# Attention and two MLPs on one core: when loads are asked for, and which attention steps carry the MLP's first x, its scale and two chunks

## The diff under test

The loads are issued one step earlier in SyncE's program, each behind the wait that frees its buffer, and the store of aT goes between q and k. The x groups are split over steps 3 and 4, two each; the sum and root are in step 5, the reciprocal, refinement, scaling and splitting in step 6. Chunk 0 and chunk 1 are made in the middle of steps 6 and 7, where the scores of batches 8 and 9 would be. Some work is reordered within a step: the copy of pkT and `tp` before the transposes of a2, `front_pk` before `back_sub(b, 2)`, and `split_lo` behind the quotients.

```diff
@@ -348,7 +348,11 @@
     PK_BANK = 7
     X0_BANK = SS0_BANK = 1
     M0_BANKS = ([ps[3], ps[4]], [ps[5], ps[6]])
-    X0_AT, SUM0_AT, SCALE0_AT = B - 3, B - 2, B - 1
+
+    X0_AT = {B - 5: (0, 1), B - 4: (2, 3)}
+    SUM0_AT, SCALE0_AT = B - 3, B - 2
+
+    M0_AT = {B - 2: 0, B - 1: 1}
 
     q_in, k_in, v_in, v_in_rest, p_in = two("q_in"), two("k_in"), two("v_in"), two("v_in_rest"), two("p_in")
     ident_done = sem("ident_done")
@@ -399,22 +403,19 @@
             sp.dma_start(aTd[b, :, :, :], aT[b % 2][:, :, :]).then_inc(s.a_stored[b % 2], 16)
 
         def step(b, chunks=()):
-            if b + 1 < B:
-                if b >= 1:
-                    sp.wait_ge(s2_done, 2 * b)
-                load_q(b + 1)
             if b + 2 < B:
-                sp.wait_ge(p1_done, b + 1)
-                load_v(b + 2)
+                sp.wait_ge(s2_done, 2 * b + 2)
+                load_q(b + 2)
+            if b >= 1:
+                store_aT(b - 1)
+            if b + 4 < B:
+                sp.wait_ge(s1_done, b + 3)
+                load_kp(b + 4)
             if b + 3 < B:
-                sp.wait_ge(s1_done, b + 2)
-                load_kp(b + 3)
+                sp.wait_ge(p1_done, b + 2)
+                load_v(b + 3)
             for c in chunks:
                 load_w(c)
-            if b >= 1:
-                store_aT(b - 1)
-            if b == 0:
-                store_pk(0)
             if b + 1 < B:
                 store_pk(b + 1)
 
@@ -426,8 +427,14 @@
         load_v(1)
         sp.wait_ge(s1_done, 1)
         load_kp(2)
-        for b in range(X0_AT):
-            step(b)
+        load_q(1)
+        sp.wait_ge(p1_done, 1)
+        load_v(2)
+        sp.wait_ge(s1_done, 2)
+        load_kp(3)
+        store_pk(0)
+        step(0)
+        step(1)
 
         sp.wait_ge(s.a_stored[0], 16)
         sp.wait_ge(s.pk_stored, 16)
@@ -436,9 +443,12 @@
         sp.dma_start(s.a_raw[:, 1, :, :], aTd[0, :, :, HALF:S]).then_inc(s.a_in[1], 16)
         sp.dma_start(s.pk_c[:, :, :], pkd[0, :, :, :]).then_inc(s.pk_in, 16)
         sp.dma_start(s.pk_g[:, :, :], pkgd[0, :, :, :]).then_inc(s.pkg_in, 16)
-        step(B - 3, (0, 1))
-        step(B - 2, (2, 3))
-        step(B - 1, (4, 5))
+        step(2)
+        step(3)
+        step(4, (0,))
+        step(5, (1, 2))
+        step(6, (3, 4))
+        step(7, (5,))
 
     def store_last(sp):
         sp.wait_ge(aT_done, NU * B)
@@ -472,15 +482,17 @@
             if b == SCALE0_AT:
                 scale.refine(pool, nc.gpsimd, 0)
                 scale.scale(pool, nc.gpsimd, 0, 0)
-                scale.split_lo(pool, 0, 0)
             for j in range(NU):
                 quotient(b, j)
             if b + 1 < B:
                 front_pkg(b + 1)
-            if b == X0_AT:
-                scale.add(pool, 0, 0)
-                scale.add(pool, 0, 1)
-                scale.add_last(pool, 0)
+            if b == SCALE0_AT:
+                scale.split_lo(pool, 0, 0)
+            if b in X0_AT:
+                pair = X0_AT[b][0] // 2
+                scale.add(pool, 0, pair)
+                if pair == 1:
+                    scale.add_last(pool, 0)
 
     def copy_aT(act, b, j, bank):
         cs, n = unit2(j)
@@ -546,28 +558,24 @@
                 front_a1T(b + 1, 2)
             if b >= 1:
                 copy_aT(act, b - 1, 2, ps[T2_BANKS[2]])
-            if b == SCALE0_AT:
-                chunk_hi(1)
+            if b == B - 1:
+                chunk_hi(M0_AT[b])
             back_exp(b, 0)
             back_exp(b, 1)
-            if b == X0_AT:
-                square(0)
             if b + 2 < B:
                 front_exp(b + 2)
-            if b == X0_AT:
-                square(1)
+            if b in X0_AT:
+                square(X0_AT[b][0])
+            if b == B - 2:
+                chunk_hi(M0_AT[b])
             if b + 1 < B:
+                front_pkT(b + 1)
                 copy_aT(act, b, 0, ps[T2_BANKS[0]])
             back_exp(b, 2)
-            if b == X0_AT:
-                square(2)
-            if b + 1 < B:
-                front_pkT(b + 1)
-            if b == X0_AT:
-                square(3)
+            if b in X0_AT:
+                square(X0_AT[b][1])
             if b == SUM0_AT:
                 scale.root(act, 0)
-                chunk_hi(0)
             if b == SCALE0_AT:
                 scale.split_hi(act, 0, 0)
 
@@ -643,21 +651,21 @@
             if b + 1 < B:
                 front_inverse(b + 1)
             if b == SCALE0_AT:
-                chunk_lo(0)
+                scale.inverse(dve, 0)
             back_sub(b, 0)
             back_sub(b, 1)
-            if b == SCALE0_AT:
-                chunk_lo(1)
+            if b == B - 1:
+                chunk_lo(M0_AT[b])
             back_sum(b, 0)
             if b + 2 < B:
                 front_max(b + 2)
-            back_sub(b, 2)
+            if b == B - 2:
+                chunk_lo(M0_AT[b])
             if b + 1 < B:
                 front_pk(b + 1)
+            back_sub(b, 2)
             back_sum(b, 1)
             back_sum(b, 2)
-            if b == SUM0_AT:
-                scale.inverse(dve, 0)
 
         front_max(0)
         front_inverse(0)
@@ -781,29 +789,26 @@
             if b + 2 < B:
                 pe.wait_ge(a1T_done, 3 * b + 6)
                 s1(b + 2)
-            if b == SCALE0_AT:
-                folded.up(pe, 0, 1, M0_BANKS[1])
+            if b in M0_AT:
+                pe.wait_ge(s.pkg_in, 16)
+                if b + 1 < B:
+                    pe.wait_ge(a1T_done, 3 * b + 6)
+                folded.up(pe, 0, M0_AT[b], M0_BANKS[M0_AT[b]])
             if b >= 1:
                 pe.wait_ge(aT_done, NU * b)
             turn(b, 2)
-            if b == X0_AT:
-                pe.wait_ge(s.a_in[0], 16)
-                pe.wait_ge(s.pk_in, 16)
-                pe.wait_ge(sub2_done, NU * b + 2)
-                x(0)
             if b + 1 < B:
                 p1(b + 1)
-                if b == X0_AT:
-                    x(1)
+                if b in X0_AT:
+                    pe.wait_ge(s.a_in[0], 16)
+                    pe.wait_ge(s.pk_in, 16)
+
+                    pe.wait_ge(sub2_done, NU * b + 2)
+                    x(X0_AT[b][0])
+                tp(b + 1)
                 transpose_a2(pe, b, 0, ps[T2_BANKS[0]])
-                if b == X0_AT:
-                    x(2)
-                tp(b + 1)
-                if b == X0_AT:
-                    x(3)
-            if b == SUM0_AT:
-                pe.wait_ge(s.pkg_in, 16)
-                folded.up(pe, 0, 0, M0_BANKS[0])
+                if b in X0_AT:
+                    x(X0_AT[b][1])
 
         pe.wait_ge(ident_done, 2)
         s1(0)
```

## What the kernel has to compute

```python
def _attn_ref(q, k, v, p):                    # 8 batches, 8 heads, 576 tokens, 64; p: 32 rows
    p_packed = sm_attn(p, k, v)               # softmax(p k^T / 8) v
    return sm_attn(q, p_packed, p_packed)     # softmax(q pk^T / 8) pk

def _moe_ref(x, w_gate, w_val, w_out, rms_g): # x: 4608 x 512, d_ff 1536
    rms = np.sqrt(np.mean(x * x, axis=-1, keepdims=True) + 1e-06)
    xn = x / rms * rms_g
    g = xn @ w_gate
    silu = g * (1.0 / (1.0 + np.exp(-g)))
    return silu * (xn @ w_val) @ w_out

def _moe2_ref(x, w_in, w_out):                # d_ff 2048
    h = x @ w_in
    return (h * (1.0 / (1.0 + np.exp(-1.702 * h)))) @ w_out
```

## The kernel as it stood

| | before |
|---|---|
| median of 3 runs | 1626.15 us |
| the profiled execution | 1627.14 us |
| its span | 1625.1 us |
| TensorE busy | 1578.7 us, 97% |
| VectorE, ScalarE, GpSimd busy | 537.0, 592.5, 518.0 us |
| TensorE busy, 100 to 120 and 120 to 140 us | 14.71 and 11.60 of 20 us |
| TensorE busy, from 180 us on | all of every stretch read |
| moved by DMA, 0 to 140 us | 42.88 MB, 306 GB/s |
| one load of k, q, v (with its rest) | 1152 KB each |
| one store of aT, of pk, of pkg | 576, 64, 64 KB |

### Profiler output for the unedited kernel

The page is one execution under the profiler, slowest core; times in us unless marked ns, Lnnn a source line. Parts: engine busy times, 40 slices in busy tenths (PEclk is TensorE's granted clock), DMA queues, the critical chain, the costliest instruction groups (busy, mean ns, idle before and its releaser), DMA issues.

```text
span 1625.1 us, 26443 instructions
## 1 busy us (share of the span) xinstructions
PE 1578.7 (97%) x10520; PEld 1333.2 (82%) x10520; DVE 537.0 (33%) x992; ACT 592.5 (36%) x1172; POOL 518.0 (32%) x523
## 2 busy tenths in 40 slices
PE   6877999999999999999999999999999999999999
PEld 3446889898989898898988888888888888888887
DVE  3754444545454444444421212111121212121211
ACT  4645444444444444444434322222222323232322
POOL 1235433332333323234556322222232322222221
PEclk9979999999999999999999999999999999999999
DMA  8983100000000000011222100001010101010000
GB/s 298 366 327 96 54 26 23 24 23 7 25 22 25 15 25 22 25 48 42 92 72 73 52 0 26 26 0 52 0 52 0 52 0 52 0 52 0 26 0 26
DMA packets 40754, 87.23 MB, mean 54 GB/s; under 512 B 3072, under 2 KB 20480, under 8 KB 36864
## 3 DMA queue, kind: packets, MB, share of 16 engines
q1 hardware_dynamic: 40704, 86.52, 15.4%
HBM read 61.87 MB, written 24.64 MB: 53 GB/s over the span
## 4 chain that ended last, share of the span: by engine, by line
PE 54%; issue 28%; POOL 11%; DMA 2%; DVE 2%; ACT 2%; POOLq 0%; SPq 0%; DVEq 0%
PE ps L1060 19%; PE ps L1073 18%; POOL h_part L1221 9%; PE ps L1307 5%; PE ps L1315 5%; PE ps L219 3%; PE ps L128 1%; DMA p_sb<-pT 1%; POOL x_part L262 1%; DMA pkd<-pk 1%; PE ps L153 0%; PE ps L676 0%; PE ps L735 0%; PE ps L746 0%; PE ps L693 0%
## 5 line engine op out<-in xcount | busy, mean ns | idle before, releaser
L1060 PEld LDWEIGHTS ps<-h_part,w_rest 128*128 128x128 f32 x2304 | 313.5, 188 | 51.9 <-issue 50.0
L1221 POOL TENSOR_TENSOR h_part<-hid,h_part 128x512 fp32r<-128x512 f32 x144 | 189.7, 1317 | 519.7 <-ACT h_part L1244 519.7
L1073 PE MATMUL ps<-a_part,m_part 128*128 128x288 f32 x2304 | 337.6, 295 | 11.1 <-POOL a_part L199 7.2
L1060 PE MATMUL ps<-h_part,w_rest 128*128 128x288 f32 x2304 | 345.6, 299 | 0.0
L1073 PEld LDWEIGHTS ps<-a_part,m_part 128*128 128x128 f32 x2304 | 315.2, 188 | 15.6 <-POOL a_part L199 7.5
L1275 DVE TENSOR_TENSOR hid<-hid,ps 128x512 f32<-128x512 f32 x144 | 99.1, 688 | 615.9 <-ACT hid L1238 615.9
L942 POOL TENSOR_TENSOR h_part<-hid,h_part 128x288 fp32r<-128x288 f32 x192 | 158.4, 825 | 435.2 <-ACT h_part L982 435.2
L1238 ACT ACTIVATE hid<-ps 128x512 f32<-128x512 f32 x144 | 86.4, 600 | 418.5 <-PE ps L1307 418.5
L1027 DVE TENSOR_TENSOR hid<-hid,ps 128x288 f32<-128x288 f32 x192 | 86.6, 451 | 293.8 <-ACT hid L980 293.5
L982 ACT ACTIVATE h_part<-hid 128x288 fp32r<-128x288 f32 x192 | 85.7, 446 | 209.2 <-DVE hid L1030 209.2
L1315 PE MATMUL ps<-w_third,h_part 128*128 128x512 f32 x648 | 155.1, 391 | 0.8
(11 more groups left out here) (98 smaller groups left out, 1227.8 us busy)
## 6 DMA issues: line engine op xcount, KB each, us to landing
k<-kT SPq DMA_DIRECT2D x8, 1152.0 KB, 12.5
q<-qT SPq DMA_DIRECT2D x8, 1152.0 KB, 8.0
yT<-y_out SPq DMA_DIRECT2D x16, 576.0 KB, 3.1
x_raw<-yT SPq DMA_DIRECT2D x9, 1024.0 KB, 6.6
v<-v SPq DMA_DIRECT2D x8, 1024.0 KB, 10.5
stage<-w SPq DMA_DIRECT2D x32, 256.0 KB, 3.3
out<-o_out SPq DMA_DIRECT2D x8, 1024.0 KB, 5.0
w_gv<-w_gv SPq DMA_DIRECT2D x6, 1024.0 KB, 11.5
```

The lines of the kernel that those rows point to most:

```text
L1060: last = nc.tensor.matmul(y_ps[:, k, 0:N], w_rest[:, f, at:at + P], h_part[:, f % R, h, 0:N], start=(f == 0 and j == 0), stop=(f == F - 1 ...
L1073: last = nc.tensor.matmul(bank, s.m_part[:, c, w, Q, at:at + P], s.a_part[:, h, a, Q, 0:N], start=(Q == 0 and j == 0), stop=(Q == NQ - 1 a ...
L1221: nc.gpsimd.tensor_tensor(h_part[:, f % R, 1, :], hid[:, f % R, :], h_part[:, f % R, 0, :].bitcast(F32), ALU.subtract).then_inc(h_lo, 1)
```

## Measured

Change in run time: -0.23%.

| | before | after |
|---|---|---|
| median | 1626.28 us (12 runs, 1623.26 to 1626.68) | 1621.20 us (12 runs, 1619.44 to 1623.80) |
| ratio to before, 95% interval | | 0.9977 (0.9970 to 0.9985) |
| profiled execution, its span | 1627.14, 1625.1 us | 1622.98, 1621.0 us |

The account below looks back on a forecast made before the run. It took a loop from engine to engine of about 12 us a step as the bound, DMA nearly full beside it. 19.3 us won less 7.5 returned gave 11.8, so 1626.2 became 1614.4 us; 8 in 10 for 1608.5 to 1621.5.

Parts of the forecast that it names:

- the quicker steps run into the transfers: 1.5 us: Attention steps: about 4.3 MB asked for in each takes 11.7 us at 369 GB/s, so 1.5 us is given back.
- strongest way to the other side: Attention: pk's single buffer waits for its queued store, 2 us in seven steps, ending at 1630 us; slower by over 0.2%: 0.05.
- moving the whole root and scaling chain a step earlier: Steps 5 and 6: quotients and exponentials wait for root, reciprocal, refinement and scaling; 1.5 us given back.
- The wait for the copy of lT: TensorE's wait behind the root and chunk 0 on ScalarE: 2.55 us, counted as won.
- The end gap: MLP entry: last exponential and a 1.28 us table load still precede the first sigmoid; second gate product waits, 2.5 us given back.
- The 7.19 us wait for the scaled x: Entry to the gated MLP: TensorE's wait for the low part of the scaled x, 7.19 us, counted as won.
- The x groups cost about what was counted: Attention: x groups, two to a step, stand in the short waits for pk and pkT; 2 us given back.
- The waits for k and p: Attention: TensorE's waits for the loads of k and p, 1.70 and 1.11 us, counted as won.

## Looking back

### Why the prediction was right in its mechanisms and wrong in its size

**The main cause.** The change gained 5.1 us, 1626.28 to 1621.20 us (0.9977), where 11.8 us were forecast. The missing part went into a wait for a store. pk has one buffer, its 64 KB store to DRAM stood behind the megabytes of loads that the new order asks for just ahead of it, and VectorE couldn't write the next pk for 5.83 us in step 3 and 1.36 us in step 0, 7.2 us in all (in a second execution 5.7 us, over three steps). About 3 us of that in step 3 came from SyncE, which was still issuing v when pk was ready to be stored. TensorE stood idle for 6.18 us there and then ran at half its clock from 68 to 76 us. With a second buffer for pk alone the kernel took 1614.61 us (0.9938), beside 1621.49 us (0.9981) for the change on the same chip. With second buffers for pk and pkg it took 1612.20 us (0.9918). That is 9.0 us below the change, more than the missing 6.7 us; where the rest comes from is partly open. Whether pk's store put ahead of the loads would do as well as a second buffer wasn't run.

**The step that failed** is the term "the quicker steps run into the transfers: 1.5 us". What it stood for measured 6.9 us, the time that a second buffer for pk alone gave back, and it was another kind of wait. It was worked out as a rate: 4.3 MB in a step at 369 GB/s. The rate wasn't what held the steps. With both second buffers steps 1 and 2 took 9.8 us each at 406 to 409 GB/s, and no load came late. (4.3 MB in 9.8 us would be about 440 GB/s, an estimate; the slack was being used up, and it lasted for these steps.) What held them was the time for which one buffer is locked: from writing pk to the landing of its store. From issue to landing it took a median of 9.1 us and at most 12.6 us after the change, 7.6 and 12.5 us before, against a step of 9.8 us; before its issue it could stand up to 3 us more. In the longest case, 53.85 to 69.51 us, the buffer was locked for 15.7 us. The prediction had this mechanism as its strongest way to the other side, priced at 2 us in each of seven steps and thus at a slower kernel. It came in two steps only in one trace, in three in another, for 7.2 and 5.7 us. So it belonged in the sum, at about 7 us, rather than in the tail. Both traces before and after had a landing of 12.5 us or more at the first such store, so it could have been read from the trace before that one store can outlast a step.

The store itself is small. By the fit in the Trainium skill ("DMA: Bandwidth & Descriptors", "Anatomy of one DMA — SWDGE (gpsimd) path": 2.0 us and the bytes at 436 GB/s), which is for another issuing path, 64 KB would be an estimated 2.2 us alone. The traces go below that: the shortest landing of this store before the change was 1.5 us, and it is the figure to use here. The longest after the change was 12.6 us, so most of it is the place in the queue.

**The sum of the squares was left out.** The prediction gave 1.5 us for moving the whole root and scaling chain a step earlier and nothing for the product that sums the squares. TensorE's wait for it was 1.33 us before and 3.73 us after the change, because GpSimd has quotients and pkg ahead of the adds. The moved x groups aren't what made the wait grow: with the new order of loads alone, x and sum in their old places, it was 3.21 us:

```profile
96.14 1.30 PE L153 MATMUL ps<-sq,ones 128*128 128x288 f32 x2 [3.21 <-POOL sq L147]
```

There as after the change TensorE ran the last x group in 0.70 us instead of 1.22 us (at the full granted clock instead of half) and came to the product sooner. That this is all of the growth isn't shown. With the product moved later in the step, on top of the two second buffers, the kernel took 1606.64 us instead of 1612.20 us. The wait for the copy of lT, 2.55 us, was taken as gone; it came back as 1.95 and 1.05 us, behind the root's table load in one step and the high part of the scaled x in the next.

**The end gap was judged right in kind, not quite in size.** The 7.19 us wait for the scaled x went, and the second gate product waited for the last exponential and a table load of 1.28 us, as forecast. The return was 2.45 us there, 1.06 us for chunk 1's low part and 1.76 us before the second value product. Net 3.4 us were won between the attention's last product and the first of `down`, against 4.7 us forecast.

**The x groups cost about what was counted**, 2 us. In an execution with both second buffers and the sum moved later, with the granted clock at 1.00 from 60 to 80 us, the two steps that carry them took 10.7 and 10.6 us, beside 9.8 us for a step without: 1.7 us.

**The waits for k and p went as forecast**, 1.70 and 1.11 us. The new order of loads alone, in the kernel before, took 1622.52 us (0.9983, 0.9971 to 0.9995). The changed kernel with the old order of loads took 1626.61 us (1.0004): TensorE then waited 6.51 us for q. Without the early loads the rest of the change gained nothing, and together with the quicker steps they made pk's store late.

**Not counted was a gain.** The reordering within a step (pkT and `tp` ahead of the transposes of a2, pk ahead of the last back_sub) brought step 2 to 9.8 us. With only the loads moved that step took 10.6 us and likewise had no wait for a transfer. The reordering was never run alone. The shorter steps are also why the landing time of a store came to matter: with only the loads moved, VectorE waited 0.2 us for it in all.

### What to carry to other kernels

When loads are asked for earlier, look at every single buffer that a store must empty: compare the time from its write to the landing of its store, the issue's delay and the place behind the new loads included, with the step that is hoped for, not with the step before. A rate that suffices doesn't show that a small store lands in time. And when a change lets TensorE come to a product sooner, ask what stands ahead of its last producer on that engine; taking away 3.35 of 3.73 us of TensorE's waiting gave 3.9 us in the step's trace and 5.6 us between the medians.

### What was not expected of the hardware

A wait of TensorE can cost more than its length. On one chip the first four steps took 50.8 us in the changed kernel and 41.9 us with a second buffer for pk alone: 8.9 us, for VectorE's waits of 5.7 us. In the former the granted clock was 0.50 from 32 to 36 and from 56 to 60 us, right behind TensorE's waits of 3.77 and 2.66 us, and from 20 to 80 us it was 0.80 on the mean against 0.91. In the first trace of the changed kernel it was 0.50 from 68 to 76 us, behind 6.18 us of idleness. Not all of such a gain lasts: the medians of these two kernels lie 6.9 us apart.

The granted clock also fell without a wait of that length. With both second buffers it was 0.70 from 60 to 64 us, though TensorE had been busy for 3.69 of the 4 us before and had waited no longer than 0.93 us at a time since 48 us. What set that off isn't shown.

The saturated DMA engines moved between 349 and 409 GB/s in stretches of 20 us of much the same transfers: 349 from 40 to 60 us in the first trace of the change and 364 in the second, 406 with both second buffers, 402 with pk's alone. What sets the rate wasn't settled; it differed between two executions of one kernel, 393 and 400 GB/s from 20 to 40 us.
